# One level of Strassen's scheme for the gate and value products of a gated layer

**Trace summary.** The page is one execution under the profiler, slowest core; times in us unless marked ns, Lnnn a source line. Parts: engine busy times, 40 slices in busy tenths (PEclk is TensorE's granted clock), DMA queues, the critical chain, the costliest instruction groups (busy, mean ns, idle before and its releaser), DMA issues.

```text
span 1179.7 us, 19155 instructions
## 1 busy us (share of the span) xinstructions
PE 1153.5 (98%) x6654; PEld 974.4 (83%) x6654; DVE 678.6 (58%) x1455; ACT 478.3 (41%) x955; POOL 476.0 (40%) x469
## 2 busy tenths in 40 slices
PE   5889999999999999999999999999999999999998
PEld 2367777777778888888899999888888888899998
DVE  7988888888979986676677787543200200200201
ACT  7967778787833333333333333111111111111111
POOL 0057777777775443243252352752111111111111
PEclk9989999999999999999999999999999999999999
DMA  7834435362223200000000010331000000000000
GB/s 235 279 104 139 153 108 167 102 192 71 69 81 99 80 1 1 1 0 0 0 1 1 2 45 27 101 88 36 36 1 1 36 0 0 8 29 1 28 1 27
DMA packets 46169, 69.34 MB, mean 59 GB/s; under 512 B 3840, under 2 KB 25504, under 8 KB 46112
## 3 DMA queue, kind: packets, MB, share of 16 engines
q1 hardware_dynamic: 46112, 68.61, 18.7%
HBM read 53.26 MB, written 15.34 MB: 58 GB/s over the span
## 4 chain that ended last, share of the span: by engine, by line
PE 92%; DVE 1%; issue 0%; POOL 0%; POOLq 0%; DVEq 0%
PE banks L884 14%; PE banks L886 14%; PE banks L885 14%; PE bank L884 10%; PE bank L886 10%; PE bank L885 10%; PE banks L557 7%; PE bank L599 6%; PE bank L583 5%; PE bank L605 2%; PE bank L579 1%; DVE probs L704 1%; PE banks L952 0%; DVE x_low L877 0%; DVE X L1469 0%
## 5 line engine op out<-in xcount | busy, mean ns | idle before, releaser
L1493 DVE TENSOR_TENSOR X<-X,banks 128x512 f32<-128x512 f32 (+1 forms) x60 | 38.0, 633 | 292.7 <-PE banks L886 292.7
L884 PE MATMUL banks<-x_high,w_high_rest 128*128 128x512 f32 (+1 forms) x560 | 206.3, 368 | 0.0
L886 PE MATMUL banks<-x_high,w_low_rest 128*128 128x512 f32 (+1 forms) x560 | 205.6, 367 | 0.0
L885 PE MATMUL banks<-x_low,w_high_rest 128*128 128x512 f32 (+1 forms) x560 | 205.6, 367 | 0.0
L1515 POOL TENSOR_TENSOR product<-X,product 128x512 fp32r<-128x512 f32 (+1 forms) x59 | 69.8, 1183 | 336.2 <-ACT product L1452 336.2
L1284 POOL TENSOR_TENSOR product<-raw_qk,product 128x512 fp32r<-128x512 f32 (+1 forms) x80 | 96.9, 1211 | 226.5 <-ACT product L1157 226.5
L884 PE MATMUL bank<-product,w_high_rest 128*128 128x512 f32 (+1 forms) x400 | 147.1, 368 | 0.0
L886 PE MATMUL bank<-product,w_low_rest 128*128 128x512 f32 (+1 forms) x400 | 146.9, 367 | 0.0
L885 PE MATMUL bank<-product,w_high_rest 128*128 128x512 f32 (+1 forms) x400 | 146.8, 367 | 0.0
L704 DVE CUSTOM_DVE_ANT_0 probs<-banks,bias 128x576 f32<-128x576 f32 (+1 forms) x160 | 119.5, 748 | 16.0 <-PE banks L557 8.1
L652 ACT ACTIVATE probs<-probs,by_row 128x576 f32<-128x576 f32 (+1 forms) x160 | 123.3, 771 | 10.7 <-DVE by_row L704 9.5
(11 more groups left out here) (119 smaller groups left out, 2362.6 us busy)
## 6 DMA issues: line engine op xcount, KB each, us to landing
raw_qk<-in_qk SPq DMA_DIRECT2D x30, 576.0 KB, 3.8
bias_scratch<-bias_stage SPq DMA_DIRECT2D x36, 288.0 KB, 3.4
bias<-bias_scratch SPq DMA_DIRECT2D x32, 288.0 KB, 3.4
w_raw<-in_w_out SPq DMA_DIRECT2D x28, 256.0 KB, 2.6
values<-in_v SPq DMA_DIRECT2D x16, 320.0 KB, 4.0
w_raw<-in_w_in SPq DMA_DIRECT2D x16, 256.0 KB, 2.9
w_raw<-in_w_gate SPq DMA_DIRECT2D x12, 256.0 KB, 3.3
w_raw<-in_w_val SPq DMA_DIRECT2D x12, 256.0 KB, 3.3
```

Of the source, the lines that this page charges most:

```text
L884: nc.tensor.matmul(out, high, x_high, start=start, stop=False)
L885: nc.tensor.matmul(out, high, x_low, start=False, stop=False)
L886: return nc.tensor.matmul(out, low, x_high, start=False, stop=stop)
```

**Starting point.**

- time, median of 3 runs: 1181.07 us (1179.74 to 1182.19)
- span of the profiled execution: 1179.7 us, 19155 instructions
- PE, PEld busy: 1153.5 us (98%), 974.4 us (83%)
- DVE, ACT, POOL busy: 678.6 us (58%), 478.3 us (41%), 476.0 us (40%)
- chain that ended last: PE 92%, DVE 1%
- DMA queue q1: 46112 packets, 68.61 MB, 18.7% of 16 engines' span

**Task.**

```python
# attention: softmax(q @ k.T / 8 + bias) @ v, 4 x 8 heads, 576 positions, head width 64;
# bias = relu(psi_rel / psi_i * w1 + b1) @ w2
def _moe_ref(x, w_in, w_out):            # x [2304, 512], w_in [512, 2048]
    h = x @ w_in
    g = h * np.cos(h)
    return (g @ w_out).astype(np.float32)

def _moe2_ref(x, w_gate, w_val, w_out, rms_g):   # w_gate, w_val [512, 1536]
    rms = np.sqrt(np.mean(x * x, axis=-1, keepdims=True) + 1e-06)
    xn = x / rms * rms_g
    g = xn @ w_gate
    silu = g * (1.0 / (1.0 + np.exp(-g)))
    val = xn @ w_val
    return (silu * val @ w_out).astype(np.float32)
```

**Modification.** The gate and value products take the tokens in three passes of 768. In a pass the weight matrix (512 features by two hidden chunks of 128, 768 columns of hidden width apart) and the tokens (512 features by two groups of 384) are each cut into 2 x 2 blocks, and the four output blocks come from seven block products instead of eight (Strassen's scheme with shared sums). A unit is one such group of a gate or value pair: 7 products of 2 x 3 matmuls of 384 columns. ScalarE copies four intermediate sums from PSUM, and VectorE adds them to the final ones (joins). The down product keeps its plain form, in sets of 12 matmuls of 384 columns, each added to the output in SBUF. The weights and their four sums are formed on VectorE, split on ScalarE and GpSimd and written to DRAM in tiles 1 to 4 of the cosine layer, and in the gated layer they are loaded again in each pass. The sums and parts of the first pass's tokens are formed in the cosine layer's last tile. GpSimd's loop there is unrolled.

```diff
...
+U1 = 2 * C1
 RAW = 3
 HEAD = 8
-AHEAD = 8
 NSUB = 4
 SUB = NT // NSUB
 ACT_PARTS, DVE_PARTS = (2, 3), (0, 1)
+TN = 384
+PASSES = TOK // (2 * TN)
+HALF = KC // 2
+NF2 = F2 // P // 2
+TOPS = WOPS = 7
+UCOLS = WOPS * HALF * P
+DCOLS = 4 * HALF * P
+SETS = 2 * KC
+UP_UNITS, DOWN_UNITS = 2 * NF2, NF2
+PIECES = [(k, part) for k in range(UP_UNITS + DOWN_UNITS) for part in range(4 if k < UP_UNITS else 2)]
+FIRST_PIECE = [PIECES.index((k, 0)) for k in range(UP_UNITS + DOWN_UNITS)]
+CHUNKS_A_UNIT = 3
+TOKEN_OP_AT = {9: 0, 10: 1, 11: 5, 12: 2, 13: 3, 14: 4, 15: 6}
+TOKEN_SUMS_AT = {11: (0, 1), 12: (2,), 13: (3,)}
...
-    def first_gate_and_value(self, pe):
-        pe.wait_ge(self.weights.split, U1 + 2)
-        self.up(pe, self.gate_ps, U1, TILES_T, True, NT).then_inc(self.gate_ready, 1)
-        self.up(pe, self.val_ps[0], U1 + 1, TILES_T, False, NT).then_inc(self.val_ready, 1)
-def cos_layer_phase(nc, block, sb, sem_of, norm, features, weights, chunks, att):
+PRODUCTS = ((0, 0, True), (1, 1, True), (2, 3, True), (0, 4, False), (3, 2, True), (2, 6, False), (0, 5, False))
+SNAPSHOTS = ((0, 0), (2, 2), (0, 3), (3, 4))
+JOINS = ((0, 1, 1), (2, 2, 5), (3, 0, 6), (1, 0, 6))
+class Gated:
...
+    def unit_sum(self, dve, k, i):
+        s1, s2, s3, s4 = (self.unit_sums[:, s, :] for s in range(4))
+        a11, a12, a21, a22 = (self.raw[:, a, h * HALF * P:(h + 1) * HALF * P] for a in range(2) for h in range(2))
+        out, left, right, op = ((s1, a21, a22, ALU.add), (s3, a11, a21, ALU.subtract), (s2, s1, a11, ALU.subtract),
+                                (s4, a12, s2, ALU.subtract))[i]
+        if i == 0:
+            dve.wait_ge(self.raw_in, 32 * (k + 1))
+            if k > 0:
+                dve.wait_ge(self.piece_low, FIRST_PIECE[k])
+        elif i > 1:
+            dve.wait_ge(self.summed, 4 * k + 2 * i - 3)
+        dve.tensor_tensor(out, left, right, op).then_inc(self.summed, 1)
...
+    def make_high(self, act, n):
+        k, part = PIECES[n]
+        source, _, wide = self.piece(n)
+        if part < 2:
+            act.wait_ge(self.raw_in, 32 * (k + 1))
+        else:
+            act.wait_ge(self.summed, 4 * k + part + 1)
+        if n >= 2:
+            act.wait_ge(self.piece_stored[n % 2], 16 * (n // 2))
+        act.activation(self.stage[n % 2][:, 0, 0:wide], source, ACT.Copy).then_inc(self.piece_high, 1)
+    def make_low(self, pool, n):
+        source, _, wide = self.piece(n)
+        stage = self.stage[n % 2]
+        pool.wait_ge(self.piece_high, n + 1)
+        pool.tensor_tensor(stage[:, 1, 0:wide], source, stage[:, 0, 0:wide].bitcast(F32), ALU.subtract).then_inc(self.piece_low, 1)
+    def store_piece(self, sp, n):
+    def store_piece(self, sp, n):
+        k, _ = PIECES[n]
+        _, at, wide = self.piece(n)
+        store = self.up_store[k, :, :] if k < UP_UNITS else self.down_store[k - UP_UNITS, :, :]
+        sp.wait_ge(self.piece_low, n + 1)
+        sp.dma_start(store.rearrange("p (a c) -> p a c", a=2)[:, :, at:at + wide],
+                     self.stage[n % 2][:, :, 0:wide].bitcast(F32)).then_inc(self.piece_stored[n % 2], 16)
...
+    def token_sum(self, eng, r, i):
+        b11, b12, b21, b22 = (self.X3[:, half * HALF:(half + 1) * HALF, self.columns(r, t)] for half in range(2) for t in range(2))
+        t1, t2, t4, t3 = (self.place(r, s) for s in (2, 3, 4, 6))
+        out, plus, minus = ((t3, b22, b12), (t1, b12, b11), (t2, b22, t1), (t4, b21, t2))[i]
+        if i == 0:
+            self.wait_normed(eng, r)
+            if r > 0:
+                for s in (3, 4, 6):
+                    eng.wait_ge(self.token_lows[s], r)
+        else:
+            eng.wait_ge(self.token_summed, 4 * r + i)
+        if r == 0 and i in (2, 3):
+            eng.wait_ge(self.token_lows[(None, None, 5, 1)[i]], 1)
+        eng.tensor_tensor(out, plus, minus, ALU.subtract).then_inc(self.token_summed, 1)
+    def token_high(self, act, r, i):
+        if r > 0:
+            act.wait_ge(self.multiplied, 7 * (2 * NF2 * r - 1) + i + 1)
+        if i in (0, 1, 5):
+            self.wait_normed(act, r)
+        else:
+            act.wait_ge(self.token_summed, 4 * r + (None, None, 2, 3, 4, None, 1)[i])
+        act.activation(self.tokens[:, i, 0, :, :], self.place(r, i), ACT.Copy).then_inc(self.token_highs[i], 1)
+    def token_low(self, eng, r, i):
+        eng.wait_ge(self.token_highs[i], r + 1)
+        eng.tensor_tensor(self.tokens[:, i, 1, :, :], self.place(r, i), self.tokens[:, i, 0, :, :].bitcast(F32),
+                          ALU.subtract).then_inc(self.token_lows[i], 1)
+    def load_up(self, sp, v):
+        if v >= 2:
+            sp.wait_ge(self.multiplied, 7 * (v - 1))
+        sp.dma_start(self.up_ring[v % 2].rearrange("p a c -> p (a c)").bitcast(F32), self.up_store[v % (2 * NF2), :, :]
+                     ).then_inc(self.up_in[v % 2], 16)
+    def load_down(self, sp, u):
+        if u >= 2:
+            sp.wait_ge(self.set_done, 4 * (u - 1))
+        sp.dma_start(self.down_ring[u % 2].rearrange("p a c m -> p (a c m)").bitcast(F32), self.down_store[u % NF2, :, :]
+                     ).then_inc(self.down_in[u % 2], 16)
...
+    def product(self, pe, v, i):
+        bank, op, first = PRODUCTS[i]
+        if i == 0:
+            if v > 0:
+                pe.wait_ge(self.joined, 4 * v)
+            pe.wait_ge(self.up_in[v % 2], 16 * (v // 2 + 1))
+        if v % (2 * NF2) == 0:
+            pe.wait_ge(self.token_lows[i], v // (2 * NF2) + 1)
+        if i in (3, 5, 6):
+            pe.wait_ge(self.snapped, 4 * v + {3: 1, 5: 2, 6: 3}[i])
+        out = self.up_banks[bank][:, 0:TN]
+        for k in range(HALF):
+            for low_weight, low_token in ((0, 0), (0, 1), (1, 0)):
+                at = (op * HALF + k) * P
+                last = self.nc.tensor.matmul(out, self.up_ring[v % 2][:, low_weight, at:at + P],
+                                             self.tokens[:, i, low_token, k, :],
+                                             start=first and k == low_weight == low_token == 0,
+                                             stop=k == HALF - 1 and low_weight == 1, skip_group_check=not first)
+        last.then_inc(self.multiplied, 1)
+    def snapshot(self, act, v, i):
+        bank, position = SNAPSHOTS[i]
+        act.wait_ge(self.multiplied, 7 * v + position + 1)
+        act.activation(self.snaps[i], self.up_banks[bank][:, 0:TN], ACT.Copy).then_inc(self.snapped, 1)
+    def join(self, dve, v, i, out):
+        snap, bank, position = JOINS[i]
+        dve.wait_ge(self.multiplied, 7 * v + position + 1)
+        dve.wait_ge(self.snapped, 4 * v + snap + 1)
+        dve.tensor_tensor(out, self.snaps[snap], self.up_banks[bank][:, 0:TN], ALU.add).then_inc(self.joined, 1)
+    def down_set(self, pe, s):
+        group, d, t, u = s // SETS, s % SETS // 2, s % 2, s // 4
+        if s % 4 == 0:
+            pe.wait_ge(self.s_low, 8 * (group + 1))
+            pe.wait_ge(self.down_in[u % 2], 16 * (u // 2 + 1))
+        if s >= 3:
+            pe.wait_ge(self.kept, s - 2)
+        else:
+            self.norm.wait_kept(pe, TILES_T - 1, s)
+        out = self.down_banks[s % 3][:, 0:TN]
+        at = d % HALF * P
+        for c in range(4):
+            high, low = (self.down_ring[u % 2][:, part, c, at:at + P] for part in range(2))
+            gh, gl = (g[:, group % 2, c, t, :] for g in (self.gh, self.gl))
+            self.nc.tensor.matmul(out, high, gh, start=c == 0, stop=False)
+            self.nc.tensor.matmul(out, high, gl, start=False, stop=False)
+            last = self.nc.tensor.matmul(out, low, gh, start=False, stop=c == 3)
+        last.then_inc(self.set_done, 1)
+    def keep(self, dve, s):
+        group, d, t = s // SETS, s % SETS // 2, s % 2
+        r, place = divmod(group, NF2 // 2)
+        out = self.X3[:, d, self.columns(r, t)]
+        ps = self.down_banks[s % 3][:, 0:TN]
+        dve.wait_ge(self.set_done, s + 1)
+        if place == 0:
+            dve.tensor_copy(out, ps).then_inc(self.kept, 1)
+        else:
+            dve.wait_ge(self.kept, s - SETS + 1)
+            dve.tensor_tensor(out, out, ps, ALU.add).then_inc(self.kept, 1)
+    def part(self, g, q, i):
+        return g[:, q // 2 % 2, q % 2 * 2 + i // 2, i % 2, :]
+    def high(self, act, q, i):
+        act.wait_ge(self.s_ready, 4 * q + i + 1)
+        if q >= 4:
+            act.wait_ge(self.set_done, SETS * (q // 2 - 1))
+        act.activation(self.part(self.gh, q, i), self.h[i], ACT.Copy).then_inc(self.s_high, 1)
+    def low(self, pool, q, i):
+        pool.wait_ge(self.s_high, 4 * q + i + 1)
+        pool.tensor_tensor(self.part(self.gl, q, i), self.h[i], self.part(self.gh, q, i).bitcast(F32), ALU.subtract
+                           ).then_inc(self.s_low, 1)
...
+    def unit_due(t, f):
+        k, phase = divmod((t - 1) * C1 + f, CHUNKS_A_UNIT)
+        if t == 0 or k >= UP_UNITS + DOWN_UNITS:
+            return None, ()
+        return k, (((0, 1), (2,), (3,)) if k < UP_UNITS else ((0,), (1,), ()))[phase]
```

(159 more changed lines are left out.)

342 lines of the change are left out of this document (157 added, 185 removed).

**Effect.** Run time stayed within half a per cent, up by 0.46%.

The changed kernel takes 1186.72 us (median of 8 runs, 1182.54 to 1190.82), against 1180.83 us before (1179.46 to 1182.19): a ratio of 1.0046, 95% interval 1.0028 to 1.0064. It is slower by half a per cent, where 1166 us was forecast.

The account below looks back on a forecast made before the run. TensorE was taken to bound the kernel where the change acts. Terms: -32 us of matmuls, +10 gated-layer waits, +7 cosine layer, -15 in sum; forecast 1166 us, 8 times in 10 between 1155 and 1181.

Parts of the forecast that it names:

- The saving: Gated layer: 3 x 432 matmuls of 512 columns and 2 x 432 of 384 become 2376 of 384, saving 31.9 us.
- the loads would hide: Gated layer: weight loads of 4.7 MB a slot of 23 us, 207 GB/s, should hide.
- 10 + 7 us of waits: Time given back: 10 us in the gated layer (6 start, 3 last slot, 1 pass starts and end), 7 us in the cosine layer.
- The starts of the passes: Gated layer: pass starts and the end together give back 1 us.
- The cosine layer: GpSimd's low parts and VectorE's sums lengthen the VectorE and ScalarE chain: 7 us, mostly in the last two tiles.
- more room: Cosine layer: 512-column tiles have more room than 384-column chunks, whose chain takes 4.39 us against 4.14 us of matmuls.
- The rival for slower: Cosine layer: sums and low parts push the chain past the matmuls, 0.7 us in 64 chunks, 45 us, 1194 us; slower 0.10.
- The start of the gated layer and the end: Uncovered joins and queued ScalarE copies before three units, 6 us; last slot's 7 us chain behind two sets, 3 us.

Follow-up runs that it names:

- its repair alone: Changed kernel with the last group's low parts 2 and 3 on VectorE and one down set of the last slot moved behind the last product: 1182.44 us.
- all fillers: Changed kernel with matmuls that compute nothing where TensorE idled, 18 each at passes 2 and 3, 14 before the last eight down sets: median 1186.44 us.
- three small repairs: Changed kernel with new order at passes 2 and 3, weight pieces' low parts on VectorE, last low parts shared and one down set moved: 1163.14 us.

**Why the prediction was wrong.**

The cause of the slower time: Strassen's scheme does save its 32 us of matmuls, but the changed kernel lets TensorE idle for 23.6 us, and after the longer stalls its clock is granted at half speed, which costs up to another 13.6 us. With the long stalls of the cosine layer and of the end gone, those of the passes halved and nothing of the scheme taken back, the kernel took 1163.1 us and beat the old one by 1.5% (interval 1.3% to 1.6%). The forecast was 1166 us, a gain of 15 us, and the kernel lost 5.9 us. Of these 21 us, by the windows of the traces, 13.6 us are the clock, 5.1 us idle at the starts of the passes and 2.5 us idle in the cosine layer, less 1.1 us that the forecast gave to the rest and that did not come.

- **The saving was sized right.** 2160 matmuls of 512 and 384 columns became 2376 of 384; the forecast was 31.9 us. Between its stalls the changed kernel ran 694 matmuls in 120 us, 172.9 ns each, where 172.4 ns was assumed, with 223 GB/s of loads beside them. The claim that the loads would hide held.
- **The step that failed: the sum counted a stall as its own length and had no term for the clock.** The forecast gave back 10 + 7 us of waits. In the changed kernel the granted clock fell to 1.2 GHz after five stalls, for 27 us in all, about half of which is lost. Three idles put by hand into the old kernel, where nothing else changed, show that idle is enough by itself: after 1.7 us the clock stayed at 1.00, after 3.3 and 5.0 us it fell, and the kernel took 15.7 us more for 10.0 us of idle. The reverse holds too: where 50 matmuls that compute nothing filled the stalls at two passes and at the end (in the version without the cosine layer's stalls), the clock stayed up, the median fell from 1171.0 to 1167.8 us, and the same stretch of the trace was 2.8 us shorter. The Trainium skill tells of such a gate in "TensorE: Matmul & The Clock Gate", section "HAM oscillation — how this bites in real kernels"; the traces agree with it in kind.
- **The starts of the passes were taken as free.** The forecast had 1 us for the starts of passes 2 and 3 and the end's store; they cost 6.1 us of idle and 6.8 us by the clock. It followed the chain at the durations of undisturbed operations. But GpSimd made token low parts at that moment, VectorE's four products took 6.09 us instead of 2.78 us, ScalarE worked in the order of its queue, and the copy that TensorE needed stood behind three operations for a later product. With another order on ScalarE and VectorE alone half of the idle and both half clocks went, and the kernel took 1180.1 us, 6.6 us less.
- **The cosine layer: right mechanism, wrong place, and the clock missing.** The forecast saw that GpSimd beside VectorE lengthens the angle's chain, and gave 7 us, mostly in the last two tiles. It cost 9.5 us of idle and 5.1 us by the clock, and 6.8 us of the idle lay in tiles 1 and 2, of 512 columns. The forecast's "more room" there was not worked out: the chain ran at 5.49 us a chunk, 6.51 us with weight sums, against 5.42 us of matmuls. The subtraction and the clamp went from 1087 and 800 ns to 1519 and 1278 ns. With GpSimd's share of the pieces given to ScalarE (as copies, the low parts not being computed) the kernel took 1169.9 us; given to VectorE, 1171.0 us; with the sums left out after the first unit 1172.3 us. So GpSimd's contention and the sums each push the chain far over only with the other.
- **The rival for slower was the right mechanism at another size.** It was put at 45 us and 1194 us, for a chain over the matmuls in all four tiles (with the forecast's own 10 us of waits in the gated layer, which its sum leaves out, it would be 1204 us). The long stalls came in two places only, at 491 and 586 us, each before the last chunk of a 512-column tile, whose up products may run one chunk less ahead of VectorE. That the excess of the chunks before is what adds up there is argued from the pace of 5.49 and 6.51 us; no run tests it by itself.
- **The start of the gated layer and the end were right as waits.** Forecast were 6 and 3 us, measured 5.5 and 2.4 us of idle; the end had 1.7 us by the clock besides, and its repair alone brought 1182.4 us (an interval that overlaps that of the changed kernel).

What stays open: in the kernels that keep the cosine layer's stalls, some runs lie 4 to 8 us above the others (with all fillers, four at 1180.3 to 1181.9 and five at 1186.4 to 1188.8 us; the changed kernel, three at 1182.5 to 1183.1 and five at 1186.5 to 1190.8 us). The five versions with those stalls gone or small spread over 2.2 to 5.2 us. The mean clock recorded for each run says how much of it is the clock: in the changed kernel it took 8.3 to 10.6 us in the three lower runs and 13.1 to 16.6 us in the five upper ones, on average 5.6 us more, where the times differ by 5.4 us; with all fillers it covers 2 of 7 us. What the other 5 us are was not seen, as no upper run of the kernel with fillers was profiled. Because a median depends on how many runs fall on either level, differences of 4 to 7 us between versions that keep the cosine layer's stalls are sure in kind by their traces, and not in size by their medians.

**What to carry to other kernels.**

A stall of TensorE has two prices, its length and what the clock takes back behind it; keep stalls short and apart, and if one cannot be removed, matmuls that compute nothing may be cheaper than rest. Before work is moved onto "free" engines, add up the serial chain of each chunk with the contended durations and compare it with the matmuls of that chunk, for each width: a few tenths of a microsecond over, repeated, can come out as one long stall at the end of a tile. And an arithmetic saving that fails may need only its order mended: here three small repairs turned 0.5% slower into 1.5% faster.

**What the runs showed of the hardware.**

- Whether half clock follows a stall is not fixed by the stall. The idle of 2.4 us before the last down sets had it behind it in the changed kernel and in two variants, and not in four others; the stalls of 3.1 us at the passes had it in 10 of 12 cases, and one of the two had none in each of the two versions with fewer or no weight sums. In the version that released the raw weights later, an idle of 2.7 us in the cosine layer had it and one of 3.0 us had none. No idle of 1.7 us or less had it. Nor did its length grow with the idle: 6.8 us behind 3.3 us, 3.4 us behind 5.0 us. So a sum for such a stall is a range, from its length to its length and 3.4 us.
- VectorE's operations with all tensors in SBUF stretched beside GpSimd: the subtraction of the angle, 0.69 us at the median in the kernel before, took up to 1.76 us, and the four products of gate and value 6.09 instead of 2.78 us. Those that read PSUM stayed at 0.68 us. The Trainium skill says in "SBUF — State Buffer", section "SBUF: two separate sides", that the two engines share one port pair, held for a whole instruction. These rows agree in kind: they show which operations stretch, and not how the ports are held.
- DMA at 223 GB/s into SBUF did not change the matmul's pace (172.9 ns, against 172.4 ns with 14 GB/s in a 384-column tile of the kernel before).
- The same start of the program does not get the same clock each time. Between 55 and 75 us, where all versions run the same attention, the mean granted clock was 0.83 in the traces of the kernel before and of the changed one, 0.74 in seven of the variants and 0.91 in three, which is 1.8 to 5.2 us of full speed. Part of the spread between the runs of one kernel can come from there.
